# Four weight tensors moved off multiples of 512 bytes in SBUF

**Profile.** One profiled execution on the slowest core, in us unless ns is written; L12 is line 12 of the kernel. 1 busy time (PEld: TensorE's weight loads), 2 busy tenths in 40 slices (PEclk: granted clock), 3 DMA queues, 4 the chain that ended last, 5 costly groups with the idle time before them and its releaser, 6 DMA issues.

```text
span 1460.7 us, 21419 instructions
## 1 busy us (share of the span) xinstructions
PE 1430.9 (98%) x8368; PEld 1177.7 (81%) x8368; DVE 798.7 (55%) x1298; ACT 598.6 (41%) x1005; POOL 126.4 (9%) x118
## 2 busy tenths in 40 slices
PE   5899999999999999999999999999999999999999
PEld 4678888888888888888888888888888888888887
DVE  6887878778787787777875652121212222131211
ACT  4455655656555565655655551211212111121211
POOL 6760000000000000000002920000000000000000
PEclk9899999999999999999999999999999999999999
DMA  6422011111111011110102310101010110101000
GB/s 232 121 89 73 23 44 52 44 54 41 44 51 44 30 65 35 60 44 23 58 1 72 108 51 1 58 0 58 7 50 22 36 57 0 57 0 57 14 14 29
DMA packets 38081, 70.16 MB, mean 48 GB/s; under 512 B 4224, under 2 KB 4224, under 8 KB 38016
## 3 DMA queue, kind: packets, MB, share of 16 engines
q1 hardware_dynamic: 38016, 69.22, 14.4%
HBM read 51.38 MB, written 17.83 MB: 47 GB/s over the span
## 4 chain that ended last, share of the span: by engine, by line
PE 85%; DVE 9%; ACT 3%; issue 2%; DMA 1%; ACTq 0%; SPq 0%; DVEq 0%
PE pair L331 28%; PE pair L333 27%; PE pair L332 27%; DVE probs_t L662 2%; DVE gsum L716 2%; DVE expo L711 2%; DVE gsum L719 2%; PE pair L373 1%; ACT g_hi L502 1%; PE pair L345 1%; ACT gsum L529 1%; ACT expo L524 1%; ACT expo L522 1%; DMA k_sb<-k_dram 1%; DVE row_sum L639 0%
## 5 line engine op out<-in xcount | busy, mean ns | idle before, releaser
L331 PE MATMUL pair<-x_hi,win_hi 128*128 128x512 f32 x1152 | 453.2, 393 | 2.7 <-DVE gsum L719 2.7
L333 PE MATMUL pair<-x_lo,win_hi 128*128 128x512 f32 x1152 | 449.3, 390 | 0.0
L332 PE MATMUL pair<-x_hi,win_lo 128*128 128x512 f32 x1152 | 449.2, 390 | 0.0
L331 PEld LDWEIGHTS pair<-x_hi,win_hi 128*128 128x128 f32 x1152 | 216.7, 188 | 49.9 <-DVE gsum L719 3.7
L333 PEld LDWEIGHTS pair<-x_lo,win_hi 128*128 128x128 f32 x1152 | 216.7, 188 | 45.6
L332 PEld LDWEIGHTS pair<-x_hi,win_lo 128*128 128x128 f32 x1152 | 216.8, 188 | 44.1
L331 PE MATMUL pair<-g_hi,wout_hi 128*128 128x512 f32 x576 | 224.3, 389 | 0.4 <-DVE g_lo L674 0.4
L332 PE MATMUL pair<-g_hi,wout_lo 128*128 128x512 f32 x576 | 224.1, 389 | 0.0
L333 PE MATMUL pair<-g_lo,wout_hi 128*128 128x512 f32 x576 | 224.1, 389 | 0.0
L502 ACT CAST g_hi<-gsum 128x512 fp32r<-128x512 f32 x144 | 89.4, 621 | 280.6 <-DVE gsum L719 271.5
L762 DVE TENSOR_TENSOR branch_max<-pair,first_branch 128x512 f32<-128x512 f32 x54 | 37.4, 692 | 294.0 <-PE pair L333 276.6
(11 more groups left out here) (71 smaller groups left out, 1349.2 us busy)
## 6 DMA issues: line engine op xcount, KB each, us to landing
q_sb<-q_dram SPq DMA_DIRECT2D x36, 256.0 KB, 3.3
k_sb<-k_dram SPq DMA_DIRECT2D x36, 256.0 KB, 3.8
v_sb<-v_dram SPq DMA_DIRECT2D x36, 256.0 KB, 3.1
out_dram<-stage SPq DMA_DIRECT2D x36, 256.0 KB, 2.0
y_scratch<-stage SPq DMA_DIRECT2D x32, 256.0 KB, 2.2
y_raw<-y_scratch SPq DMA_DIRECT2D x32, 256.0 KB, 3.2
raw<-w_out_dram SPq DMA_DIRECT2D x22, 256.0 KB, 2.8
raw<-w_max_dram SPq DMA_DIRECT2D x18, 256.0 KB, 2.6
```

The source lines that it names most:

```text
L331: pe.matmul(ps, w_hi, x_hi_, start=start, stop=False)
L332: pe.matmul(ps, w_lo, x_hi_, start=False, stop=False)
L333: return pe.matmul(ps, w_hi, x_lo_, start=False, stop=stop)
```

**Old kernel.**

- time before, median of 2: 1464.78 us (1464.49 to 1465.06)
- profiled execution: 1462.51 us, span 1460.7 us
- TensorE matmul, weight load: 98%, 81% of the span
- VectorE, ScalarE, GpSimd: 55%, 41%, 9%
- granted clock, mean: 0.996

**Computes.**

```python
scores = q_c @ k_c.T / sqrt(64)            # chunks of 64 tokens
attn = softmax(scores) @ v_c               # -> x: 4608 x 512
h = x @ w_in                               # 512 x 2048
g = maximum(h, 0) + log1p(exp(-abs(h)))
y = g @ w_out                              # 2048 x 512
m = maximum(maximum(y @ w1, y @ w2), y @ w3)   # 512 x 768 each
out = m @ w_out2                           # 768 x 512
```

**Patch.** The pad ahead of the weights was 224 words of 4 bytes per partition and set the four weight tensors, and all that lies behind them, at multiples of 512 bytes. Now the pad is cut in five, of 448, 64, 128, 192 and 64 bytes, and these stand ahead of each weight tensor and behind the last. The sum is the same 896 bytes, so `x_hi0` and all behind it stay where they were. `win_hi` lies 64 bytes past a multiple of 512, `win_lo` 128, `wout_hi` 256 and `wout_lo` 448. No instruction, shape, order or wait is changed.

```diff
-        sb("to_slab", [P, TOK // 2 - 32])
+        sb("to_64", [P, 112])
         win_hi = sb("win_hi", [P, FB, TOK], F32R)
+        sb("to_128", [P, 16])
         win_lo = sb("win_lo", [P, FB, TOK], F32R)
+        sb("to_256", [P, 32])
         wout_hi = sb("wout_hi", [P, FB, TOK], F32R)
+        sb("to_448", [P, 48])
         wout_lo = sb("wout_lo", [P, FB, TOK], F32R)
 
+        sb("to_512", [P, 16])
         x_hi0 = sb("x_hi0", [P, KT, TOK], F32R)
```

**Estimate beforehand.** The prediction took TensorE to bound the kernel and expected no weight-load growth that uses up the 39 ns of room, so the change added zero and the time stayed 1465 us, with a range of 1459 to 1482 us.

**Effect.** The kernel now needs 1.4% more time.

The kernel with the moved weights takes 1485.37 us (1484.85 to 1485.88) against 1464.78 us before: 1.0141 times as long, 95% interval 1.0097 to 1.0184. The span of the profiled execution is 1482.9 us.

The account below looks back on a forecast made before the run.

Parts of the forecast that it names:

- TensorE bounds the kernel: Wherever the four tensors are used, TensorE was taken as the limit, busy for 98% of the span at 2.4 GHz.
- writers and readers of the tensors on the other engines would not matter: GpSimd, ScalarE and VectorE access lies off the path setting the end, except at the start and second-stage tile edges.
- the weight loads would not grow: Loads of 128x128 weights beside the matmuls, 188 ns each, were expected to have no growth that uses up 39 ns.
- a load may grow by 39 ns: A weight load could go from 188 to 227 ns before its end passes the next matmul's start.
- the sum is zero: Moving the four weight tensors was forecast to add nothing to the kernel's time, 1465 us.
- the small loads showed no break: 64-column weight loads, half beginning 256 bytes past a multiple of 512, ran 32 in 0.59 us without visible break.
- The way to slower that was named: Straddling weight slices cost each of 5,832 matmuls 13.3 ns more, 78 us, giving 1543 us; slower by over 2%: 0.20.
- the straddle's 78 us: Total over 5,832 matmuls if weight slices straddling a multiple of 512 bytes take TensorE's reading time twice.

**Why the prediction was wrong.**

The main cause: the change brought the weights and the moving operands of TensorE's matmuls to different offsets modulo 256 bytes in SBUF, and TensorE then started its matmuls further apart. A product of three matmuls took 693 ns in place of 680 ns, 32 cycles of 2.4 GHz more, for `win_*` and for `wout_*` alike, and stayed at 680 ns for the one set of weights that was not moved, but for the first product of each stretch. With 1,944 such products this makes 25.9 us; the kernel lost 20.6 us, 1464.78 to 1485.37.

What shows it, in nanoseconds per product in the second stage, offsets modulo 512 bytes as high, low. "Tokens" stands for the moving operands and all else that lies behind the weights:

| weights `win_*` | tokens | `win_*` product | weights `wout_*` | `wout_*` product | kernel |
|---|---|---|---|---|---|
| 0, 0 | 0 | 680 | 0, 0 | 680 | 1464.78 us |
| 64, 64 | 64 | 680 | 64, 64 | 680 | 1464.35 us |
| 256, 256 | 0 | 680 | 256, 256 | 680 | 1462.13 us |
| 256, 0 | 0 | 680 | 256, 0 | 680 | 1463.55 us |
| 0, 0 | 64 | 687 | 0, 0 | 687 | 1473.41 us |
| 448, 0 | 0 | 687 | 0, 64 | 693 | 1479.52 us |
| 64, 128 (the change) | 0 | 693 | 256, 448 | 694 | 1485.37 us |
| 64, 64 | 0 | 700 | 128, 128 | 697 | 1493.65 us |

These are figures of single stretches; the means over all products of the second stage with every start on record lie within 1 ns of them. In the first stage, from 165 us on, the means differ from these by 2 ns at most (681 and 680 ns before, 694 and 692 ns with the change), but for the row with 448, 0: there the `win_*` products took 692 ns.

Three other causes fall by the same figures. It is not where the weights lie as such, nor how they lie to PSUM, which did not move: with all of SBUF 64 bytes further on, a product stays at 680 ns. It is not that high and low weights lie apart: 64, 64 costs 20 ns and 256, 0 nothing. And it is not that TensorE now meets the reads and writes of others. Of the 512 fully recorded `win_*` products of the second stage with the change, 141 ran while VectorE, ScalarE, GpSimd and the DMA queues did nothing, and they took 693.3 ns; the other 371 took 693.4 ns.

- **That TensorE bounds the kernel** was right, and so was the view that writers and readers of the tensors on the other engines would not matter: their busy times stayed within 3 us, and TensorE's share of the chain that ended last rose from 85% to 92% of the span.
- **That the weight loads would not grow** was right by its letter: 188 ns before and after. The step that failed is the one drawn from it, that the time is safe as long as a load may grow by 39 ns before its end passes the next matmul's start, and so that "the sum is zero". The pitch of the matmuls, the distance from one start to the next, grew from 226.7 to 231.1 ns though no load did. A term for the relation of a weight slice to the moving operand was not in the sum; it was worth 13.3 ns a product. The length of the load was the wrong row to guard the sum with.
- **That the small loads showed no break** at 256 bytes was a true reading, and the runs agree that 256 costs nothing: all weights 256 bytes off took 1462.13 us. But the one offset that the trace before could speak of is a free one, and it was used as evidence on 64, 128 and 448. Besides, weights and moving operand of each of these small products are the same slice of two tensors, so they share their offset, and the row could not show what a difference costs.
- **The way to slower that was named**, a slice that straddles a multiple of 512 bytes and is read twice, for 78 us, is refuted. With all tensors 64 bytes off together every large weight slice straddles, and the kernel took 1464.35 us; with the four weight tensors at 256 they straddle too, 1462.13 us. That theory asked for 13.3 ns more for every matmul. The change cost 13.3 ns for every product of three.
- **The range**, 1459 to 1482 us, missed by 3.4 us, since nothing between zero and the straddle's 78 us was priced. That the time stayed within 2%, the likeliest outcome by the forecast at 0.75, was luck of the offsets chosen: with 64 and 128 bytes, equal for high and low, the kernel lost 2.07%.

Of the pages, the Trainium skill, SBUF — State Buffer, section "Operand start alignment", says that an operand may start at any multiple of its element size, and that this is about legality and not speed. The runs agree: offsets of 64 and 128 bytes run, and they cost up to 2.07%. The Trainium skill, SBUF — State Buffer, section "Door 1: The DMA port swizzle", has a note on cachelines that speaks of lines of 16 bytes and a penalty for each access that crosses to a new one. All offsets here are multiples of 16, so by that rule each slice touches as many lines as before and the time would have stayed; the measured 693 against 680 ns decides against taking it as the only rule.

What stays open is what in the chip makes a step of 256 bytes free, and why the costs do not add up: a low weight alone at 64 bytes made a product with `wout_*` 13 ns longer, high and low both at 64 made one with `win_*` 20 ns longer, and high at 64 with low at 128 again 13 ns. The offsets tell whether there is a cost, but not how it falls. With the change, the last product's four column blocks take 690, 712, 687 and 685 ns in turn, though their weights begin 512 bytes apart; before, each takes 680 ns. Whether a weight load is held up by its own matmul's moving operand or by that of the matmul it runs beside was not separated. Offsets that are no multiple of 64 bytes, other types and other sizes of matmul were not tried.

**What to carry to other kernels.**

Where TensorE streams matmuls of this form back to back, place stationary and moving operands at the same offset modulo 256 bytes in SBUF. The common offset did not matter, whether 0 or 64 bytes. A pad of 64 bytes between weights and tokens cost 0.6% of this kernel, and other pads up to 2.1%, with no instruction changed. To see it, take the distance between starts of matmuls over a long run of them, not the duration of weight loads or busy shares.

**What the runs showed of the hardware that was not expected.**

- The pitch of matmuls with 512 columns and a 128x128 fp32r load each is 226.7 ns (680 / 3), 544 cycles at 2.4 GHz, in every case tried where the operands' offsets agree modulo 256 bytes. In the others the mean is 229 to 233.3 ns, at the same granted clock.
- The mean extra of a product with `win_*` in the second stage came in steps: 16 cycles (687 ns) with tokens at 64 and weights at 0, or high weights alone at 448; 32 cycles (693 ns) at 64 and 128; 48 cycles (700 ns) with both at 64. In the first stage the case of 448 cost 692 ns.
- The distance has a sign. Tokens 64 bytes past weights cost 7 ns a product, weights 64 bytes past tokens 20 ns.
- The three matmuls of a product do not share the extra evenly. With tokens at 64 and all weights at 0, all three have the same distance, and yet the means of the second stage are 229.2, 231.7 and 225.8 ns from one start to the next.
- The effect outlasts its cause a little. In the kernel with the change, the first product with unmoved weights behind a stretch of moved ones took 691 or 692 ns, in all nine such stretches, and the seven behind it 680 ns each. With `win_*` at 64 and `wout_*` at 128 the first three took 691, 697 and 684 ns, the next four 680 ns each, and the last 686 ns.
